# Second expert layer: the tile that may be empty first in the down product, and the next expert's weights split four pieces per block

**Profiler page.** How to read it: one execution, slowest core, us unless ns; L and a number is a source line. 1 busy time by engine, 2 the same in 40 slices (tenths; PEclk the granted TensorE clock), 3 DMA queues, 4 the chain that set the end, 5 groups by cost and what they waited for, 6 DMA issues and landing times.

```text
span 1373.4 us, 34667 instructions
## 1 busy us (share of the span) xinstructions
PE 1222.9 (89%) x10168; PEld 1202.2 (88%) x10169; DVE 809.4 (59%) x2523; ACT 556.0 (40%) x1378; POOL 426.0 (31%) x511
## 2 busy tenths in 40 slices
PE   6895553889999999999999977899999999999996
PEld 6885442879999999999999967899999999999996
DVE  7997777946666766667676663343433444443332
ACT  3443222035435534444454323354444545544442
POOL 1002000014343343443433432233333433333333
PEclk9996566579999999999999987899999999999998
DMA  8994100001221212131312131213131123211111
GB/s 254 294 293 142 61 0 0 0 24 46 93 88 62 96 46 92 46 107 31 107 42 96 46 100 47 96 48 105 40 108 43 56 85 103 101 46 40 46 46 39
DMA packets 72452, 110.50 MB, mean 80 GB/s; under 512 B 10447, under 2 KB 57298, under 8 KB 72435
## 3 DMA queue, kind: packets, MB, share of 16 engines
q1 hardware_dynamic: 43090, 54.82, 12.0%
q0 software_dynamic: 18624, 44.60, 10.8%
q10 hardware_dynamic: 10720, 10.88, 2.6%
HBM read 78.34 MB, written 33.37 MB: 81 GB/s over the span
## 4 chain that ended last, share of the span: by engine, by line
PE 78%; DVE 10%; issue 7%; DMA 3%; POOL 1%; ACT 1%; DVEq 1%; ACTq 0%; POOLq 0%; SPq 0%
PE wide L957 31%; PE bank L945 26%; PE wide_a L945 9%; PE bank L936 3%; PE bank L922 3%; PE wide_a L974 2%; DVE state L1102 2%; DVE feed L1089 1%; DVE x_in L1149 1%; PE wide_a L967 1%; DMA z_list<-z_i,place_i 1%; DMA z_rows<-z 1%; DVE worse_bf L1142 1%; DVE best L1141 1%; DVE sig L1175 1%
## 5 line engine op out<-in xcount | busy, mean ns | idle before, releaser
L1378 DVE SCALAR_TENSOR_TENSOR h_lo<-bank,h_hi 128x256 fp32r<-128x256 f32 x510 | 207.9, 423 | 383.9 <-ACT h_hi L707 372.7
L957 PE MATMUL wide<-w_hi,h_hi 128*128 128x256 f32 x1304 | 369.1, 283 | 0.0
L957 PE MATMUL wide<-w_lo,h_hi 128*128 128x256 f32 x1304 | 361.7, 277 | 0.0
L957 PE MATMUL wide<-w_hi,h_lo 128*128 128x256 f32 x1304 | 361.6, 277 | 0.0
L945 PE MATMUL bank<-x_hi,w_hi 128*128 128x256 f32 x1020 | 295.0, 289 | 20.1 <-issue 16.7
L945 PE MATMUL bank<-x_hi,w_lo 128*128 128x256 f32 x1020 | 287.4, 282 | 0.0
L945 PE MATMUL bank<-x_lo,w_hi 128*128 128x256 f32 x1020 | 287.2, 282 | 0.0
L707 ACT ACTIVATE h_hi<-bank 128x256 fp32r<-128x256 f32 x510 | 190.8, 383 | 209.5 <-PE bank L945 193.8
L957 PEld LDWEIGHTS wide<-w_hi,h_lo 128*128 128x128 f32 x1304 | 245.8, 189 | 0.0
L957 PEld LDWEIGHTS wide<-w_lo,h_hi 128*128 128x128 f32 x1304 | 245.4, 188 | 0.0
L957 PEld LDWEIGHTS wide<-w_hi,h_hi 128*128 128x128 f32 x1304 | 245.0, 188 | 0.0
(11 more groups left out here) (222 smaller groups left out, 1964.4 us busy)
## 6 DMA issues: line engine op xcount, KB each, us to landing
w_raw<-in_moe_w_dram SPq DMA_DIRECT2D x32, 1024.0 KB, 7.5
z_rows<-z POOLq DMA_DIRECT2D x40, 260.0 KB, 2.8
f_in<-in_f_logit_dram SPq DMA_DIRECT2D x19, 512.0 KB, 5.3
x_in<-in_x_dram SPq DMA_DIRECT2D x19, 512.0 KB, 5.9
y_rows<-y_tok ACTq DMA_DIRECT2D x19, 512.0 KB, 3.7
rows<-z_rows,idx POOLq DMA_INDIRECT x92
out_dram<-o_rows,token_id POOLq DMA_INDIRECT x90, 2.5
rows<-y_rows,idx POOLq DMA_INDIRECT x82
```

The lines of the kernel that those rows point to most:

```text
L957: last = nc.tensor.matmul(z_ps[s][:, 0:D], hs[:, k, s * P:(s + 1) * P], w2_of(w, ws, k), start=(k == 0 and n == 0), stop=(k == FC - 1 and ...
L1378: v.scalar_tensor_tensor(out=h_lo[:, k, :], in0=h_ps[k % HB][:, 0:NB * P], scalar=0.0, in1=h_hi[:, k, :].bitcast(F32), op0=ALU.max, op1=AL ...
```

**Old kernel.**

| what | value |
|---|---|
| time, median of 3 runs | 1374.75 us (1374.24 to 1374.98) |
| the profiled execution's own time | 1375.08 us |
| its span in the profile | 1373.4 us |
| TensorE matmul busy | 1222.9 us, 89% of the span |
| VectorE busy | 809.4 us, 59% |
| ScalarE busy | 556.0 us, 40% |
| GpSimd busy | 426.0 us, 31% |
| blocks in the second layer (down evictions x90, two each) | 45 |
| mean granted TensorE clock | 0.924 |

**Reference program.**

```python
def _moe2_ref(x, w_gate, w_output_gate, w1, w2):   # N, D, E, F = (10112, 256, 8, 1024)
    logits = x @ w_gate
    e_idx = np.argmax(logits, axis=1)
    logits_s = logits - logits.max(-1, keepdims=True)
    probs = np.exp(logits_s)
    probs /= probs.sum(-1, keepdims=True) + 1e-09
    gate_w = probs[np.arange(N), e_idx]
    eom = 1.0 / (1.0 + np.exp(-(x @ w_output_gate)))
    out = np.zeros((N, D), dtype=np.float32)
    for e in range(E):
        mask = e_idx == e
        if not mask.any():
            continue
        h = np.maximum(x[mask] @ w1[e], 0.0)
        ye = h @ w2[e]
        out[mask] = gate_w[mask, None] * eom[mask, e, None] * ye
    return out
```

**Change tried.** In the second layer the down product takes its tiles in the order 1, 0 where it took 0, 1: the tile that may be empty, with its two branches, now stands ahead of tile 0, and ScalarE evicts in the same order. The waits for the low parts of the hidden rows now stand in front of both tiles' matmuls. The next expert's weights are split in four pieces behind each of the first two blocks, and the loop for what remains runs only for experts of fewer than two blocks. The first layer keeps two pieces behind each of four blocks.

```diff
                         with eng.Fori(0, blocks) as i:
                             body(known(b0 + i, 0, BLOCKS2 - 1), ws, (lambda: (i, full)) if halves else
-                                 (lambda: split_if(lambda: split(i, 2, PIECES // 2))))
+                                 (lambda: split_if(lambda: split(i, 4, PIECES // 4))))
                         if piece:
                             def rest():
-                                with eng.If(blocks < PIECES // 2):
-                                    with eng.Fori(0, PIECES // 2) as i:
+                                with eng.If(blocks < PIECES // 4):
+                                    with eng.Fori(0, PIECES // 4) as i:
                                         with eng.If(i >= blocks):
-                                            for j in range(2):
-                                                piece(following, 1 - ws, i * 2 + j)
+                                            for j in range(4):
+                                                piece(following, 1 - ws, i * 4 + j)
...
-                for s in range(NB):
-                    act.wait_ge(m2["z"], g * NB + (NB + s + 1))
+                for p, s in ((0, 1), (1, 0)):
+                    act.wait_ge(m2["z"], g * NB + (NB + p + 1))
                     nc.scalar.activation(o_rows[:, s, :], z_ps[s][:, 0:D], ACT.Copy,
                                          scale=pay_cur[:, s, 1:2]).then_inc(m2["zev"], 1)
...
-            def down(m, g, ws, tiles=range(NB)):
-                for s in tiles:
-
-                    pe.wait_ge(m["zev"], g * NB + (s + 1))
+            def down(m, g, ws, tiles=((0, 0), (1, 1))):
+                for p, s in tiles:
+
+                    pe.wait_ge(m["zev"], g * NB + (p + 1))
                     for k in range(FC):
-                        if s == 0:
+                        if p == 0 or len(tiles) == 1:
                             pe.wait_ge(m["hev"], g * FC + (k + 1 + HB))
...
                 i, full = split()
-                down(m2, g, ws, [0])
                 with pe.If(i < full):
-                    down(m2, g, ws, [1])
+                    down(m2, g, ws, [(0, 1)])
                     pe.sem_inc(s_free, 1)
                 with pe.If(i >= full):
-                    pe.wait_ge(m2["zev"], g * NB + 2)
+                    pe.wait_ge(m2["zev"], g * NB + 1)
                     nc.tensor.matmul(z_ps[1][:, 0:D], ones_bf[:], worse_bf[:, 0:D // E, :].rearrange("p t e -> p (t e)"),
                                      start=True, stop=True).then_inc(m2["z"], 1)
                     pe.sem_inc(s_free, 1)
+                down(m2, g, ws, [(1, 0)])
```

**Forecast.** In the second layer TensorE runs nearly without a gap inside an expert, so only its waits between experts can be won. 6.9 + 1.2 = 8.1 us off 1374.75 gave 1366.7 us, range 1363.5 to 1369.5.

**After the run.** New time over old: 0.9935, so faster.

The changed kernel takes 1365.62 us (median of 8 runs, 1363.67 to 1370.26) against 1374.41 us (8 runs, 1372.36 to 1376.49) for the kernel before. The ratio is 0.9935 with a 95% interval of 0.9921 to 0.9949, so it is faster by 8.8 us, about 0.65%. The profiled execution spans 1362.1 us against 1373.4 us. That pair is a favourable one: the profiled execution of the changed kernel, 1363.67 us, is the fastest of its eight, and the one of the kernel before, 1375.08 us, lies above its median, so what is read from the pair adds up to more than the 8.8 us between the medians.

The account below looks back on a forecast made before the run.

Parts of the forecast that it names:

- the long gap: Second layer, behind the first expert of three blocks: of 6.6 us TensorE idle time, 5.1 us go.
- its restart: First 18 matmuls behind that three-block expert: 4.20 us become 2.38 us, so 1.8 us of slow restart go.
- the branches: Six later expert changes of the second layer: 0.2 us of each 1.43 us gap is branch work, about 1.2 us in all.
- the two additional pieces on ScalarE and VectorE: Added by the split: 1.13 us on ScalarE ahead of the eviction, 1.29 us on VectorE; neither reaches TensorE.
- The strongest way to the other side: Branches and eight more waits ahead of the down product open 0.2 us in each of 45 blocks, 9 us, giving 1376.9 us.
- The end behind the last matmul: End of the second layer: not shortened, because GpSimd's queue of gathers and scatters runs on there.

**Why the prediction was right, and where its terms were off.**

The prediction was 1366.7 us in a range of 1363.5 to 1369.5 us; 1365.62 us was measured. The direction and the main cause were right. That the sum came so close is partly luck. It took off 8.1 us. In the profiled pair all three gains that it named were larger (5.8 us for the long gap where it had 5.1, 2.6 for its restart where it had 1.8, 3.6 for the branches where it had 1.2), a bonus of 3.1 us was not foreseen and a cost of 2.6 us was missed, which gives 12.5 us; the medians lie only 8.8 us apart.

**Main cause: the leftover loop behind the three-block expert.** The kernel became faster mainly because TensorE no longer waits behind that expert for weight pieces that are split after its last block. The prediction said that two such pieces hold TensorE for 6.6 us there, and that 5.1 us of it and the slow restart go. Shown: with four pieces behind each of the first two blocks in that one expert alone, and the old tile order, the gap fell to 1.29 us and the kernel took 1364.48 us against 1373.97 us, 0.9941 (0.9921 to 0.9962) of the time before. With the new tile order alone the 6.6 us gap stayed and the gain was 2.7 us. In the changed kernel the gap is 0.85 us, so 5.3 us of it come from the pieces and about 0.4 us more from the order.

**The restart was mis-sized.** I counted 1.8 us from the first 18 matmuls. The slow clock reached beyond them: from the restart to the next transposes it is 8.56 us before (877.90 to 886.46) and 5.92 us after (873.65 to 879.57), 2.6 us. The granted clock was 0.50, its 1.2 GHz level, in the last 3 us of the idle time and in the 5 us behind the restart.

**The branches were mis-sized.** I estimated that 0.2 us of the idle time at each of the six later expert changes is the work of the two branches, 1.2 us in all. The gaps fell from 1.96, 1.43, 1.92, 1.44, 1.93 and 1.46 us to 1.35, 0.86, 1.40, 0.85, 1.26 and 0.87 us, 3.6 us in all or 0.6 us each. (The longer gaps, about 0.5 us more, come at every second change, where the loop over pairs of experts turns.) The row of the kernel before at such a change shows the stand-in matmul (the small one that takes the place of an empty tile's down product) as the last thing in front of the gap:

```profile
1188.31 0.28 PE L1026 MATMUL wide<-worse_bf,ones_bf 128*128 128x256 bf16 x1
1190.52 0.38 PE L945 MATMUL bank<-x_hi,w_hi 128*128 128x256 f32 x1 [1.93 <-issue]
```

and the row of the changed kernel at the same change, where useful matmuls now run to the end:

```profile
1180.64 0.28 PE L957 MATMUL wide<-w_hi,h_lo 128*128 128x256 f32 x1
1182.19 0.38 PE L945 MATMUL bank<-x_hi,w_hi 128*128 128x256 f32 x1 [1.26 <-issue]
```

That the order alone does this is shown, since with the old split and the new order the later gaps shrank to 0.86 to 1.40 us, and with the new split and the old order they stayed at 1.44 to 1.95 us. Why is argued and not shown: it fits that TensorE's sequencer now passes the branches, and begins the end of the loop, while 24 matmuls are still to be done. The branches, the place of the stand-in matmul and ScalarE's order of eviction changed together and were not taken apart.

**A bonus that was not foreseen: fewer slow restarts.** Two of the 1.9 us gaps before were followed by a granted clock of 0.66 over the next 5 us, and each cost about 1.5 us more up to the down product (7.90 us from 1097.39 to 1105.29, against 6.35 us from 1051.42 to 1057.77). The moved branches brought the gaps of this kind to 1.26 to 1.40 us, and all restarts then ran at full clock: 3.1 us in the profiled pair. This share differs from execution to execution: with the four pieces in the first expert alone the three gaps of 1.89 to 1.93 us stayed, and none was followed by a slow restart.

**A cost that was missed: the gathered rows come late.** The prediction put at nothing what the two additional pieces on ScalarE and VectorE do to TensorE. On their own engines no wait of TensorE for them shows, but the next weight load starts when the last piece is split. With two pieces in a block the load was issued 1.40 us ahead of the block's second gather of rows, and TensorE did not wait:

```profile
1004.80 0.37 SPq L424 DMA_DIRECT2D w_raw<-in_moe_w_dram  x1
1006.20 0.97 POOL L571 DMA_INDIRECT rows<-z_rows,idx  x1 [0.31 <-issue]
```

With four pieces, in the changed kernel, it is issued only 0.36 us ahead of it:

```profile
1110.76 1.15 POOL L571 DMA_INDIRECT rows<-z_rows,idx  x1 [0.89 <-POOL idx L567]
1111.86 0.37 SPq L424 DMA_DIRECT2D w_raw<-in_moe_w_dram  x1
1112.22 0.97 POOL L571 DMA_INDIRECT rows<-z_rows,idx  x1 [0.30 <-issue]
1119.94 0.66 PE L936 MATMUL bank<-ident,rows 128*128 128x128 f32 x4 [1.01 <-DMA rows<-z_rows,idx]
```

The transposes, which need the gathered rows, begin 7.7 us after the second gather was issued, 1.01 us late; before the change they began 6.3 us after it. So the load starts about 1 us later against the gathers of its block. The longest of the three waits, 1.34 us, came in another way: there GpSimd stood idle for 2.10 us between the two gathers, without a wait that the profile shows, and issued the second one 2.15 us behind the load, at 1160.04 us. All four profiles with four pieces in every expert have this at the same load; what holds GpSimd there is open. By the Trainium skill, "DMA: Bandwidth & Descriptors", section "Issuing engines are not separate DMA queues", DMAs of all issuing engines run on the same 16 DMA engines and interleave. The trace agrees: in stretches of 5 us with a load in them (from 877.90, 1097.39 and 1190.52 us of the kernel before) the DMA share is 0.97 to 1.03 of all 16, against 0.21 in one without (from 1051.42 us). That the load keeps the second gather's rows back is the reading that fits the waits of 1.01 and 0.24 us; it is argued from the times of issue. The waits for rows cost 2.6 us in this profile and 3.5 us in another of the same kernel; with the pieces spread three, three and two over three blocks they vanished and the kernel took 1361.87 us. Four pieces are not the only way to such a wait: with the new order and the old split there were 0.8 us of it.

The strongest way to the other side, a new gap of 0.2 us in each of 45 blocks from branches and waits ahead of the down product, did not happen. From 845 us on, the changed kernel's waits of TensorE are the seven expert changes and the three for rows, and a block takes 11.35 us from transposes to transposes (879.57 to 890.92) where it took 11.34 us (1035.35 to 1046.69). The end behind the last matmul was not shortened, as predicted: 12.4 us in both profiles.

The sum of the profiled pair: 5.8 us (first gap) + 2.6 (its restart) + 3.6 (six gaps) + 3.1 (two restarts) - 2.6 (rows) = 12.5 us, against 12.1 us by which the second layer became shorter. Over eight runs each the gain is 8.8 us, and 11.1 us by the ratio in a comparison on another chip: one profiled pair doesn't give the mean of the clock's share, and this pair was the changed kernel's fastest execution against a slower one of the kernel before.

**What to carry to other kernels.**

Work that is spread over "the first n blocks" has a leftover path for short groups; read from the trace how many blocks the shortest group really has, because a leftover loop of one group of three blocks was worth 0.6% here. Try the branches of a loop body ahead of a run of matmuls instead of behind it: here that took 0.6 us off the gap at each of six ends of such a loop. When splitting work more coarsely, look at what its last piece triggers: here a load of 2 x 1 MB moved by about 1 us against the gathers, and the waits for rows that came with it took back some 3 us, and a spread of 3, 3 and 2 pieces kept the gain without that.

**What the runs showed of the hardware.**

Whether a short gap costs a slow restart is not fixed. Of twelve gaps of 1.81 to 1.96 us at expert changes (in the kernel before, in two executions of it with four pieces per block and the old order, and in the one with four pieces in the first expert alone) five were followed by a granted clock of 0.66 over the next 5 us and seven by 1.00. Of the 42 gaps of 0.78 to 1.46 us at expert changes, in the eight profiles together, none was followed by a lower clock. By the Trainium skill, "TensorE: Matmul & The Clock Gate", section "What's actually happening", the clock gate is set by how busy TensorE has been recently, and the default state is throttled; the 0.50 behind the 6.6 us gap agrees with it. So the value of shortening a gap can be larger than the gap: here 3.6 us less of idle time brought up to 3.1 us more.

At a granted clock of 1.00 the same 18 matmuls of 256 columns take 2.04 us in some stretches (at 1041.25 us of the kernel before) and 2.12 us in others (at 1054.51 us). All eight profiles have both; the cause is open.
